# Convolution and two wide layers on one core: a lead-in with the band built four heads at a time, weights queued behind x, transposes by rows, first passes by bank

## The chip, the cores and the metric

The kernel runs on one core of a Trainium2 chip. The metric is device time in microseconds (us) of one execution; lower is better. Where the text speaks of "the span", it means the time from the first to the last instruction of the profiled execution.

## What is computed

The reference takes x of shape (2, 4096, 192) and does three things in a row, all in float32:

```python
# 1. causal convolution over 7 tokens; each of 8 heads has its own softmaxed taps, 24 features a head
w = exp(weight - max(weight)); w = w / (sum(w) + 1e-9)          # weight: (8, 7)
x = einsum('hk,bskhg->bshg', w, windows_of_7(x_padded)).reshape(8192, 192)
# 2. first layer: 192 -> 2048 -> 192, leaky ReLU
h = x @ w_in1;  x = maximum(0.01 * h, h) @ w_out1
# 3. second layer: 192 -> 2048 -> 192, a rational function of h
h = x @ w_in2
P = a0 + a1*h + a2*h**2 + a3*h**3
Q = 1 + |b0|*|h| + |b1|*h**2
out = (P / (Q + 1e-6)) @ w_out2
```

## The kernel before

The 8192 tokens are cut into 16 blocks of 512. In each block the 2048 hidden features are worked through in 8 *pairs* of two 128-row tiles, so that there are 128 pairs for either layer. Activations lie with features on partitions and the 512 tokens along the free dimension. Each operand of a matmul is split into a high and a low part in a reduced format, and each product is made of several passes: `up` (192 to 256 hidden rows) is 10 matmuls of 512 columns for a pair, and `down` (256 hidden rows to 192) is 10 as well.

**The order of the work is written out by hand.** Every engine runs `every_step(step, tail)`: `step(n)` for n from -10 (`LEAD` = 10) to 117, then a different tail for the last ten. Step n does pair n of the second layer and pair m0 = n + 10 of the first. On TensorE (PE) a usual step is `up(1, n)`, `up(0, m0)`, `down(1, n-2)`, `down(0, m0-1)`, 40 matmuls. At a few phases of the 8 steps of a block the step also has the convolution of a later block (`convolve`), the transposes of its result (`transpose_x`) or those of a finished block's output. For n below 0 there is no second-layer work; in these steps PE runs `up(0, m0)` and one `down(0, ...)`, and the other engines have time to split the weights.

**The ten steps ahead and what feeds them.** Weights come in 16 pieces (8 for each layer) into seven staging slots, `stage`, which are the buffers `pol`, `den` and `rec` before the second layer uses them. ScalarE (ACT) copies a piece to its high part (`split_hi`) and VectorE (DVE) subtracts to get the low part (`split_lo`). `split_with(m0)` says which pieces are split in which step. Pieces 0 and 1 are split in two column halves each (`split_hi_part`, `split_lo_part`), and their six DMAs are issued by ACT (`stage_part(act, ...)`) behind the exponential of the taps. SyncE (SP) issues the load of the taps, the loads of x of block 0, waits until those four halves have landed, and then issues pieces 2 to 4; it waits for the first convolution before it loads x of block 1 and goes on with the pieces. A piece k from 7 on waits for the low split that frees its slot.

**The convolution's band.** The convolution is a matmul with a band matrix for each head, built on DVE from the taps: the maximum, the subtraction, (exponential on ACT), a remainder mask `same`, `picked` (taps times mask, 392 elements a row), its sum `tap_cyc` in cyclic order, the sum of the taps, plus 1e-9, reciprocal, the product, and `band` in two halves of four heads. PE's `convolve(0)` waits for a half of the band before the first head of that half. Before it, PE does `warm(WARM_UP[0])`, that is 9 products of the identity with itself (two instructions each); 2 more stand behind the convolution and 2 behind the transposes.

**From the convolution to the first pair.** `copy_conv` moves the result out of PSUM, one half of the heads on ACT and one on DVE. `transpose_x` then makes 10 transposes: for each of five token tiles, one into bank 0 (features 0 to 127) and one into bank 1 (the last 128 features, of which 64 are used), and signals once, `s_xt`. `split_xt` on ACT copies the high part of bank 0 and then of bank 1; on DVE it subtracts for the low part of bank 0, then of bank 1. `up(0, 0)` goes bank by bank: five terms into the first, then five into the second, and waits, ahead of terms 0, 2 and 3 of the first bank, for the high part, the low part and the lower 64 rows of x (`xt_ready`). The same holds for `up(1, 0)`, which waits for the parts of the first layer's output (`x2_ready`), made by `split_x2` on ACT and DVE when `down(0, 7)` is done.

**The second layer's chain.** For pair n: `absolute`, `first_power` and `slope` on ACT, `polynomial` on DVE (two instructions; the second sets `s_pol`), `denominator` on GpSimd (POOL), `reciprocal` on ACT (a table function and a square), then `quotient_hi`, `product` and `residue` on DVE, and `quotient_lo` on POOL. PE's step n begins with a wait for `s_pol` to reach n, since `up(1, n)` overwrites the PSUM tensor h2 that the polynomial of pair n-1 reads. DVE and ACT do these in order, with the leaky ReLU and the split of pair m0 of the first layer among them.

Of the kernel before, what the change touches and what calls it, by code (L numbers as in the profile page):

```python
# [23 lines left out]
ALU = mybir.AluOpType  # L24
# [18 lines left out]
WARM_UP = (9, 2, 2)  # L43


def conv_mlp_mlp(nc: bass.Bass, x, weight, w_in1, w_out1, w_in2, w_out2, a, b, out):
# [23 lines left out]
    with ExitStack() as ctx:  # L70
# [34 lines left out]
        taps = sb("taps", [CROWS, H, K])  # L105
        tap_stat = sb("tap_stat", [CROWS, 2, H])
# [10 lines left out]
        same_tap = bass.AP(same_all.tensor, same_all.offset, [[2 * K - 1, CROWS], [0, H], [1, K], [1, K]])  # L117
        picked = out_tok[0:CROWS, :, :].rearrange("p a d -> p (a d)")[:, 0:H * K * K]
# [47 lines left out]
        s_tap = sem("tap_steps")  # L166
        s_inside = sem("inside_steps")
# [10 lines left out]
        s_conv_b = sem("conv_rest_copied_act")  # L178
        s_xt = sem("xt_in_psum")
# [144 lines left out]
        def _(sp):  # L324
# [107 lines left out]
        def _(act):  # L432
# [169 lines left out]
        def _(dve):  # L602
# [26 lines left out]
            def copy_conv(c):  # L629
# [4 lines left out]
            V.memset(one[:, :], 1.000001).then_inc(s_coef, 1)  # L634
            dve.wait_ge(s_taps, 16)
# [4 lines left out]
            dve.wait_ge(s_diagonal, 2)  # L640
            V.tensor_reduce(same[:, :], diagonals, op=ALU.max, axis=AX_X).then_inc(s_same, 1)
            dve.wait_ge(s_same, 1)
            dve.wait_ge(s_tap, 3)
            V.tensor_tensor(picked.rearrange("p (h j k) -> p h j k", h=H, j=K),
                            taps[:, :, :].unsqueeze(2).to_broadcast([CROWS, H, K, K]), same_tap,
                            ALU.mult).then_inc(s_tap, 1)
            V.tensor_reduce(tap_stat[:, 1, :], taps[:, :, :], op=ALU.add, axis=AX_X).then_inc(s_tap, 1)
            dve.wait_ge(s_tap, 4)
            V.tensor_reduce(tap_cyc[:, :, :].rearrange("p h j -> p (h j)"),
                            picked.rearrange("p (m k) -> p m k", k=K), op=ALU.add, axis=AX_X).then_inc(s_tap, 1)  # L650
            dve.wait_ge(s_tap, 5)
            V.tensor_scalar(tap_stat[:, 1, :], tap_stat[:, 1, :], 1e-9, None, ALU.add).then_inc(s_tap, 1)
            dve.wait_ge(s_tap, 7)
            V.reciprocal(tap_stat[:, 0, :], tap_stat[:, 1, :]).then_inc(s_tap, 1)
            dve.wait_ge(s_tap, 8)
            V.tensor_tensor(tap_cyc[:, :, :], tap_cyc[:, :, :],
                            tap_stat[:, 0, :].unsqueeze(2).to_broadcast([CROWS, H, K]), ALU.mult).then_inc(s_taps_ready, 1)
            dve.wait_ge(s_taps_ready, 1)
            dve.wait_ge(s_inside, 3)
            for half in range(2):  # L660
# [135 lines left out]
        def _(pe):  # L796
# [66 lines left out]
            def up(m, pair0, dst, ready, done):  # L863

                for half in range(2):
# [3 lines left out]
                    for j, (lhs, part) in enumerate(terms):  # L869
                        if half == 0:  # L870
                            ready(j)
# [235 lines left out]
```

## Time and profile before

| what | value |
|---|---|
| runs | 1269.49, 1269.6 and 1273.44 us; median 1269.6 |
| profiled execution: its own time | 1270.19 us |
| profiled execution: span | 1268.2 us |
| PE busy | 1244.5 us (98% of the span) |
| ACT busy | 1043.2 us (82%) |
| DVE busy | 1038.6 us (82%) |
| POOL busy | 612.0 us (48%) |
| chain that ended last, by engine | PE 92%, DVE 5%, ACT 1%, issue 1% |

The time of the execution is 2.0 us more than its span. "Busy" of PE counts matmuls that overlap; the profile models their ends. The chain is followed back from the last instruction to what released it at each step. The granted clock is the share of full speed that the throttle granted TensorE.

### The profile page before, as it was taken

What the parts mean: (1) busy time and instruction counts of PE and PEld (TensorE: products, weight loads), DVE (VectorE), ACT (ScalarE), POOL (GpSimd) and SP (SyncE); (2) the same over time, 40 slices, a digit from 0 to 9 for tenths busy, and PEclk for the clock granted to TensorE, in tenths of its full rate; (3) what the DMA queues carried; (4) which work ended last, traced back from release to release, by engine and by line L of the source; (5) the groups of instructions that cost most, each with busy time, mean ns of one, the idle gap of its engine ahead of it and who ended that gap; (6) DMA issues with size and microseconds to landing.
All of it is one profiled execution on the core that took longest, in us unless ns stands there. A gap on an engine that the chain in (4) does not pass through costs nothing.

```text
span 1268.2 us, 15041 instructions
## 1 busy us (share of the span) xinstructions
PE 1244.5 (98%) x5854; PEld 1033.2 (81%) x5854; DVE 1038.6 (82%) x907; ACT 1043.2 (82%) x1028; POOL 612.0 (48%) x269
## 2 busy tenths in 40 slices
PE   8999999999999999999999999999999999999977
PEld 7778888888888888888888888888888888878866
DVE  6668878888888878878888787888888888787898
ACT  6688888888888888888888888888888888888886
POOL 0035544545544554554554544454454455455575
PEclk9999999999999999999999999999999999999989
DMA  7200000000000000000000000000000000000000
GB/s 202 72 14 1 1 27 1 27 1 17 11 1 27 1 26 1 1 26 1 27 1 1 27 1 26 1 27 1 1 27 1 27 1 1 14 1 13 1 1 25
DMA packets 24131, 21.37 MB, mean 17 GB/s; under 512 B 1699, under 2 KB 22781, under 8 KB 24061
## 3 DMA queue, kind: packets, MB, share of 16 engines
q1 hardware_dynamic: 23453, 19.37, 5.5%
q10 hardware_dynamic: 608, 1.05, 0.3%
q8 instruction: 46, 0.75, 0.3%
q14 instruction: 24, 0.20, 0.1%
HBM read 14.12 MB, written 6.29 MB: 16 GB/s over the span
## 4 chain that ended last, share of the span: by engine, by line
PE 92%; DVE 5%; ACT 1%; issue 1%; POOL 0%; DMA 0%; POOLq 0%; DVEq 0%; ACTq 0%
PE h L872 44%; PE acc L882 9%; PE acc L889 9%; PE acc L896 9%; PE acc L897 9%; PE acc L883 9%; PE h L812 2%; DVE hi L690 1%; PE h L839 1%; DVE den L702 1%; DVE den L696 1%; DVE pol L708 1%; PE h L838 1%; PE h L826 0%; PE h L827 0%
## 5 line engine op out<-in xcount | busy, mean ns | idle before, releaser
L872 PE MATMUL h<-xs,wa 128*128 128x512 f32 x2520 | 605.8, 391 | 8.5 <-DVE pol L702 2.5
L394 POOL TENSOR_TENSOR den<-den,rec 128x1024 f32<-128x1024 f32 x123 | 296.5, 2411 | 634.1 <-DVE den L702 417.1
L872 PEld LDWEIGHTS h<-xs,wa 128*128 128x128 f32 x2520 | 472.4, 188 | 114.1 <-DVE pol L710 6.7
L399 POOL TENSOR_TENSOR lo<-den,rec 128x1024 fp32r<-128x1024 f32 x122 | 295.1, 2419 | 0.0
L690 DVE SCALAR_TENSOR_TENSOR hi<-pol,coef_a,rec 128x1024 fp32r<-128x1024 f32 x118 | 151.6, 1285 | 117.3 <-issue 75.0
L882 PE MATMUL acc<-hi,wb 128*128 128x512 f32 x496 | 197.7, 398 | 0.0
L896 PE MATMUL acc<-lo,wb 128*128 128x512 f32 x496 | 193.3, 390 | 2.6 <-POOL lo L399 2.6
L883 PE MATMUL acc<-hi,wb 128*128 128x512 f32 x496 | 193.5, 390 | 0.0
L474 ACT ACTIVATE rec<-h 128x1024 f32<-128x1024 f32 x123 | 126.3, 1027 | 81.6 <-PE h L872 81.6
L897 PE MATMUL acc<-lo,wb 128*128 128x512 f32 x496 | 193.1, 389 | 0.0
L716 DVE TENSOR_TENSOR lo<-h,hi 128x1024 fp32r<-128x1024 f32 x127 | 155.1, 1221 | 38.0 <-ACT hi L535 36.7
L708 DVE TENSOR_TENSOR pol<-pol,h 128x1024 f32<-128x1024 f32 x121 | 147.7, 1220 | 44.1 <-ACT pol L489 42.3
L531 ACT ACTIVATE h<-h 128x1024 f32<-128x1024 f32 x127 | 128.5, 1012 | 57.1 <-PE h L872 57.1
L495 ACT ACTIVATE rec<-den,one 128x1024 f32<-128x1024 f32 x123 | 141.5, 1151 | 41.2 <-POOL den L394 41.1
L696 DVE SCALAR_TENSOR_TENSOR den<-den,hi 128x1024 f32<-128x1024 f32 x125 | 153.2, 1226 | 4.3
L482 ACT ACTIVATE den<-rec,coef_b 128x1024 f32<-128x1024 f32 x123 | 153.4, 1247 | 3.8 <-POOL lo L399 0.8
L702 DVE SCALAR_TENSOR_TENSOR den<-pol,coef_a,den 128x1024 f32<-128x1024 f32 x118 | 151.6, 1285 | 4.1
L710 DVE SCALAR_TENSOR_TENSOR pol<-pol,coef_a,h 128x1024 f32<-128x1024 f32 x118 | 151.2, 1281 | 4.2
L889 PE MATMUL acc<-hi,wb 128*128 128x512 f32 x496 | 153.4, 390 | 0.4 <-DVE xs L683 0.3
L489 ACT ACTIVATE pol<-h,coef_a 128x1024 f32<-128x1024 f32 x121 | 145.1, 1199 | 0.4
L498 ACT ACTIVATE rec<-rec 128x1024 f32<-128x1024 f32 x125 | 132.7, 1062 | 4.0
L535 ACT ACTIVATE hi<-h 128x1024 fp32r<-128x1024 f32 x127 | 130.7, 1029 | 6.3 <-PE acc L897 2.4
(141 smaller groups left out, 1038.0 us busy)
## 6 DMA issues: line engine op xcount, KB each, us to landing
out<-out_tok SPq DMA_DIRECT2D x15, 384.0 KB, 2.8
spare<-in_x SPq DMA_DIRECT2D x16, 247.5 KB
rec<-in_moe_w_out SPq DMA_DIRECT2D x4, 384.0 KB, 8.0
spare<-in_x SPq DMA_DIRECT2D x16, 82.5 KB
spare<-in_x SPq DMA_DIRECT2D x16, 78.0 KB
pol<-in_moe_w_out SPq DMA_DIRECT2D x3, 384.0 KB, 7.4
den<-in_moe_w_in SPq DMA_DIRECT2D x2, 512.0 KB, 7.9
rec<-in_moe_w_in SPq DMA_DIRECT2D x4, 256.0 KB, 6.9
```

What stands on the lines that cost most here:

```text
L394: nc.gpsimd.tensor_tensor(den_of(n)[:, :], den_of(n)[:, :], rec_of(n)[:, :], ALU.mult).then_inc(s_den, 1)
L399: nc.gpsimd.tensor_tensor(lo2[n % 2][:, :], den_of(n)[:, :], rec_of(n)[:, :], ALU.mult).then_inc(s_lo2, 1)
L690: V.scalar_tensor_tensor(hi2[k][:, :], pol_3_all(n), coef_a[:, 0:1], rec_of(n)[:, :], ALU.add, ALU.mult).then_inc(s_hi2, 1)
L696: V.scalar_tensor_tensor(den_of(n)[:, :], den_of(n)[:, :], 1.000001, hi2[k][:, :].bitcast(F32), ALU.add, ALU.mult).then_inc(s_back, 1)
L702: V.scalar_tensor_tensor(den_of(n)[:, :], pol_3_all(n), coef_a[:, 0:1], den_of(n)[:, :], ALU.add, ALU.subtract).then_inc(s_res, 1)
L708: V.tensor_tensor(pol_of(n)[:, :], pol_of(n)[:, :], hidden_2_all(n), ALU.mult).then_inc(s_pol2, 1)
L872: last = T.matmul(dst[:, half, :], lhs, xs[m][:, part, :], start=(j == 0), stop=(j == 4))
L882: T.matmul(acc[m][:, 0, :], w_hi, hi[:, cols], start=first and half == 0, stop=False)
L883: T.matmul(acc[m][:, 0, :], w_lo, hi[:, cols], start=False, stop=False)
L889: T.matmul(acc[m][:, 1, :], wb[m][:, f, P:2 * P], hi[:, cols], start=first and half == 0, stop=False)
L896: T.matmul(acc[m][:, 0, :], w_hi, lo[:, cols], start=False, stop=stop)
L897: last = T.matmul(acc[m][:, 1, :], w_mix, lo[:, cols], start=False, stop=stop)
```

## The change

- **Band.** The taps' exponential goes into a new tensor `tap_exp` of eight columns, the eighth holding 1e-9, so that one sum gives the denominator and the separate addition is gone. `same` is computed ahead of the wait for the taps. `picked`, `tap_cyc`, the normalisation and `band` are each done for four heads, first all of them for heads 0 to 3, then for heads 4 to 7; the sum and the reciprocal are done once.
- **DMAs.** The six DMAs of pieces 0 and 1 are issued by SP straight behind the loads of x, and pieces 2 to 4 behind them with no wait between; ACT issues none.
- **Transposes.** `transpose_x` does the five transposes of bank 0 and signals `s_xt_top`, then those of bank 1 and signals `s_xt`; ACT's first copy waits for the former alone. This holds for all blocks.
- **First passes.** `up` for pair 0 of either layer and for pair 8 of the first goes term by term, each term into both banks.
- **Second layer's first pair.** `up(1, 0)` moves from the start of step 0 to step -1, behind `up(0, 9)` and ahead of `down(0, 8)`, and waits for nine of the first layer's low splits and not ten.
- **Warm-up.** 12 products ahead of the convolution and not 9, 2 behind it as before, none behind the transposes.
- **Splits.** The last piece is split in the step of m0 = 6 and not 7.

```diff
-WARM_UP = (9, 2, 2)
+WARM_UP = (12, 2)
...
+        tap_exp = sb("tap_exp", [CROWS, H, K + 1])
...
-            share = (1, 2, 2, 2, 2, 2, 1, 1)
+            share = (1, 2, 2, 2, 2, 2, 2)
...
             load_x(0)
-            for k in range(2):
-                for part in range(2):
-                    sp.wait_ge(s_part[k][part], 16 * (k + 1))
+            for part in range(2):
+                for k in range(2):
+                    stage_part(sp, k, part)
             for k in range(2, 5):
                 stage_weights(sp, k)
...
-            nc.scalar.activation(taps[:, :, :], taps[:, :, :], ACT.Exp).then_inc(s_tap, 1)
-            for part in range(2):
-                for k in range(2):
-                    stage_part(act, k, part)
+            nc.scalar.activation(tap_exp[:, :, 0:K], taps[:, :, :], ACT.Exp).then_inc(s_tap_exp, 1)
             nc.scalar.preload_act_table(ACT.Abs_reciprocal_sqrt)
...
             def split_xt(c):
+                act.wait_ge(s_xt_top, c + 1)
+                nc.scalar.activation(xs[0][:, 0, :], front_ps(c)[:, 0, ::-1], ACT.Copy).then_inc(s_xt_hi, 1)
                 act.wait_ge(s_xt, c + 1)
-                nc.scalar.activation(xs[0][:, 0, :], front_ps(c)[:, 0, ::-1], ACT.Copy).then_inc(s_xt_hi, 1)
...
+            def pick(half):
+                heads = slice(half * HEADS, (half + 1) * HEADS)
+                V.tensor_tensor(picked[:, heads], tap_exp[:, heads, 0:K].unsqueeze(2).to_broadcast([CROWS, HEADS, K, K]),
+                                same_tap, ALU.mult).then_inc(s_picked, 1)
...
+            pick(0)
+            V.tensor_reduce(tap_stat[:, 1, :], tap_exp[:, :, :], op=ALU.add, axis=AX_X).then_inc(s_tap_sum, 1)
+            cyclic(0)
+            dve.wait_ge(s_tap_sum, 1)
+            V.reciprocal(tap_stat[:, 0, :], tap_stat[:, 1, :]).then_inc(s_tap_rec, 1)
+            dve.wait_ge(s_tap_rec, 1)
+            norm_taps(0)
+            dve.wait_ge(s_inside, 3)
+            fill_band(0)
+            pick(1)
+            cyclic(1)
+            norm_taps(1)
+            fill_band(1)
...
-                for j, first in enumerate(CFIRST):
-                    cols = slice(COLS - CT - first, COLS - first)
-                    T.transpose(front_ps(c)[:, 0, cols], conv_sb[:, j, 0:P], eye[0:CT, 0:CT])
-                    last = T.transpose(front_ps(c)[:, 1, cols], conv_sb[:, j, D - P:D], eye[0:CT, 0:CT])
-                last.then_inc(s_xt, 1)
+                for bank, done in ((0, s_xt_top), (1, s_xt)):
+                    for j, first in enumerate(CFIRST):
+                        cols = slice(COLS - CT - first, COLS - first)
+                        rows = slice(0, P) if bank == 0 else slice(D - P, D)
+                        last = T.transpose(front_ps(c)[:, bank, cols], conv_sb[:, j, rows], eye[0:CT, 0:CT])
+                    last.then_inc(done, 1)
...
+                if pair0 == 0 or (m == 0 and pair0 == STEPS):
+                    for j in range(5):
+                        ready(j)
+                        for half in range(2):
+                            last = term(half, j)
...
-                if runs(n, PAIRS):
-                    if n == 0:
-                        pe.wait_ge(s_wlo, lo_done(PIECES + 4))
-                    wait(pe, s_pol, n)
-                    if n == 0:
-                        pe.wait_ge(s_lo1, LEAD)
-
-                    up(1, n, hidden_2(n), lambda j: x2_ready(n, j), s_h2)
+                def up_2(k0):
+                    up(1, k0, hidden_2(k0), lambda j: x2_ready(k0, j), s_h2)
+
+                if n > 0:
+                    pe.wait_ge(s_pol, n)
+                    up_2(n)
...
-                    if n == -LEAD:
-                        warm(WARM_UP[2])
...
+                if n == -1:
+                    pe.wait_ge(s_wlo, lo_done(PIECES + 4))
+                    pe.wait_ge(s_lo1, LEAD - 1)
+                    up_2(0)
                 if not alone:
                     down_1(LAG1)
```

## Rows read from the trace of the kernel before

**Rows 1.** Stretches: start:end, length, busy us of PE, PEld, DVE, ACT, POOL; clock, DMA share

```profile
7.77:13.50 5.73, 5.73 (x28) 5.49 (x29) 2.31 (x4) 3.00 (x4) 0.00 (x0) 1.00 0.48 145
...
16.14:52.19 36.05, 36.05 (x173) 30.18 (x174) 25.79 (x35) 29.13 (x34) 0.00 (x0) 1.00 0.69 168
52.19:80.94 28.75, 26.00 (x118) 19.90 (x116) 16.07 (x17) 18.50 (x19) 4.75 (x2) 1.00 0.05 14
...
90.16:1190.00 1099.84, 1098.67 (x5121) 912.04 (x5120) 912.61 (x775) 922.45 (x903) 551.34 (x231) 1.00 0.04 10
```

**Rows 2.** Chain of work that ended last, first 21 us: start, us, engine and line

```profile
4.77 0.47 DVE same L641
...
5.27 0.57 DVE out_tok L644
...
7.03 0.61 DVE band L662
...
7.77 3.50 PE acc L812 x16
...
13.38 0.17 PE acc L826
...
13.73 0.10 PE acc L826
...
15.30 0.70 DVE xs L672
...
20.24 2.27 PE acc L872 x10
```

**Rows 3.** Timeline of PE: start, us, operation, count, [idle before, releaser]

```profile
1.67 4.21 PE L802 MATMUL h<-eye 128*128 128x128 f32 x18 [1.67 <-POOL eye L375]
...
38.21 1.80 PE L812 MATMUL acc<-spare,band 110*104 110x120 f32 x16
...
52.19 0.61 PE L872 MATMUL h<-xs,wa 128*128 128x512 f32 x2
...
53.92 1.85 PE L872 MATMUL h<-xs,wa 128*128 128x512 f32 x7 [0.31 <-DVE xs L672]
...
63.78 4.82 PE L872 MATMUL h<-xs,wa 128*128 128x512 f32 x20 [0.77 <-issue]
...
71.21 4.86 PE L872 MATMUL h<-xs,wa 128*128 128x512 f32 x20 [0.34 <-DVE pol L710]
...
80.94 4.85 PE L872 MATMUL h<-xs,wa 128*128 128x512 f32 x20 [0.92 <-DVE pol L710]
```

**Rows 4.** Timeline of DVE, columns as rows 3

```profile
51.77 0.68 DVE L619 TENSOR_TENSOR wb<-pol,wb 128x512 fp32r<-128x512 f32 x1
...
60.59 0.69 DVE L683 TENSOR_TENSOR xs<-acc,fold 64x512 fp32r<-64x512 f32 x1
...
79.60 1.28 DVE L710 SCALAR_TENSOR_TENSOR pol<-pol,coef_a,h 128x1024 f32<-128x1024 f32 x1
...
88.39 1.28 DVE L710 SCALAR_TENSOR_TENSOR pol<-pol,coef_a,h 128x1024 f32<-128x1024 f32 x1
```

**Rows 5.** Stretches again, one microsecond of the DMA share, columns as rows 1

```profile
5.00:6.00 1.00, 0.88 (x5) 0.58 (x3) 0.97 (x4) 0.06 (x1) 0.00 (x0) 1.00 0.17 54
```

**Rows 6.** Timeline of SP's queue: start, us, DMA issued

```profile
2.06 0.43 SPq L331 DMA_DIRECT2D spare<-in_x  x1
```

**Rows 7.** DMA issues, first 130 us: tiles, queue, count, KB, median us to landing

```profile
pol<-in_moe_w_in ACTq DMA_DIRECT2D x2, 256.0 KB, 3.8
...
pol<-in_moe_w_in SPq DMA_DIRECT2D x1, 512.0 KB, 9.2
```

**Rows 8.** Timeline of ACT, columns as rows 3

```profile
9.51 1.15 ACT L450 ACTIVATE wa<-pol 128x512 fp32r<-128x512 f32 x2
...
66.45 1.03 ACT L474 ACTIVATE rec<-h 128x1024 f32<-128x1024 f32 x1 [4.03 <-PE h L872]
...
72.22 1.16 ACT L495 ACTIVATE rec<-den,one 128x1024 f32<-128x1024 f32 x1 [0.54 <-POOL den L394]
```

More of the change, by code:

```diff
@@ L166, in conv_mlp_mlp @@
         s_tap = sem("tap_steps")
+        s_tap_exp = sem("tap_exp_steps")
+        s_tap_sum = sem("tap_sum_ready")
+        s_tap_rec = sem("tap_sum_reciprocal")
+        s_picked = sem("taps_picked")
+        s_cyc = sem("taps_in_cyclic_order")
         s_inside = sem("inside_steps")
@@ L178, in conv_mlp_mlp @@
         s_conv_b = sem("conv_rest_copied_act")
+        s_xt_top = sem("xt_top_rows_in_psum")
         s_xt = sem("xt_in_psum")
@@ L634, in _ @@
             V.memset(one[:, :], 1.000001).then_inc(s_coef, 1)
+            V.memset(tap_exp[:, :, K:K + 1], 1e-9).then_inc(s_tap_exp, 1)
+            dve.wait_ge(s_diagonal, 2)
+            V.tensor_reduce(same[:, :], diagonals, op=ALU.max, axis=AX_X).then_inc(s_same, 1)
             dve.wait_ge(s_taps, 16)
@@ L639, in _ @@
                             ALU.subtract).then_inc(s_tap, 1)
[L640 to L660, printed above, removed]
-                heads = slice(half * HEADS, (half + 1) * HEADS)
+            def pick(half):
+                heads = slice(half * HEADS, (half + 1) * HEADS)
+                V.tensor_tensor(picked[:, heads], tap_exp[:, heads, 0:K].unsqueeze(2).to_broadcast([CROWS, HEADS, K, K]),
+                                same_tap, ALU.mult).then_inc(s_picked, 1)
@@ new lines, in cyclic, with norm_taps @@
+            def cyclic(half):
+                heads = slice(half * HEADS, (half + 1) * HEADS)
+                dve.wait_ge(s_picked, half + 1)
+                V.tensor_reduce(tap_cyc[:, heads, :].rearrange("p h j -> p (h j)"),
+                                picked[:, heads].rearrange("p h j k -> p (h j) k"),
+                                op=ALU.add, axis=AX_X).then_inc(s_cyc, 1)
+            def norm_taps(half):
+                heads = slice(half * HEADS, (half + 1) * HEADS)
+                dve.wait_ge(s_cyc, half + 1)
+                V.tensor_tensor(tap_cyc[:, heads, :], tap_cyc[:, heads, :],
+                                tap_stat[:, 0, heads].unsqueeze(2).to_broadcast([CROWS, HEADS, K]),
+                                ALU.mult).then_inc(s_taps_ready, 1)
@@ L662, in _, with fill_band @@
+            def fill_band(half):
+                heads = slice(half * HEADS, (half + 1) * HEADS)
+                dve.wait_ge(s_taps_ready, half + 1)
                 V.tensor_tensor(band[:, heads, :].rearrange("p h (m j) -> p h m j", j=K),
@@ L863, in up, with term @@
             def up(m, pair0, dst, ready, done):
-                for half in range(2):
+                def term(half, j):
                     f = 2 * (pair0 % STEPS) + half
-                    w = [wa[m][:, j, f * P:(f + 1) * P] for j in range(4)]
-                    terms = [(w[0], 0), (w[1], 0), (w[0], 1), (w[2], 2), (w[3], 2)]
-                    for j, (lhs, part) in enumerate(terms):
-                        if half == 0:
-                            ready(j)
-                        last = T.matmul(dst[:, half, :], lhs, xs[m][:, part, :], start=(j == 0), stop=(j == 4))
+                    w = [wa[m][:, i, f * P:(f + 1) * P] for i in range(4)]
+                    lhs, part = ((w[0], 0), (w[1], 0), (w[0], 1), (w[2], 2), (w[3], 2))[j]
+                    return T.matmul(dst[:, half, :], lhs, xs[m][:, part, :], start=(j == 0), stop=(j == 4))
+                if pair0 == 0 or (m == 0 and pair0 == STEPS):
[3 more added lines that the diff above has]
+                            last = term(half, j)
+                else:
+                    for half in range(2):
+                        for j in range(5):
+                            if half == 0:
+                                ready(j)
+                            last = term(half, j)
                 last.then_inc(done, 1)
```

7 lines of the change are left out of this document (5 added, 2 removed).

## The prediction, made before the change was run

> **What bounds the kernel now.** First come the stretches [rows 1]: from 90.16 us to 1190 PE is busy 1098.67 of 1099.84 us. At most 1.2 us is to be had there, so whatever the transposes by rows do to later blocks is worth nothing I can count. What is left is the lead-in. Between 16.14 and 52.19 PE is never idle; between 52.19 and 80.94 it is busy 26.00 of 28.75 us. The rest is the stretch before 16.14, where the chain of waits [rows 2] shows what sets the start: taps, DVE making the band (to 7.64), the convolution (7.77 to 11.27), copies, ten transposes, then the low part of x, ready at 16.00, with which PE goes on at 16.14. The timeline of PE [rows 3] shows the stalls of 52 to 81, and where its level of clock changes. Anything that starts PE's full work earlier, or takes a stall out of 52 to 81, moves the whole remainder, since nothing else holds it.
>
> One unit is used throughout: ten matmuls of 512 columns take 2.27 us, as in the last row of [rows 2]. That row is pair 2 and starts where pair 1 ends, at 20.24; so pair 0 ended at 17.97.
>
> **TensorE's level.** The granted clock reads 1.00 even from 7.77 to 13.50 [rows 1], but the instructions say otherwise: sixteen of the convolution take 3.50 us there and 1.64 (1.80 with the last one's drain) at 38.21 [rows 2, 3], and a transpose takes 0.17 us at 13.38 and 0.10 at 13.73 [rows 2]. So PE worked at the lower level (1.2 GHz) up to about 13.5 and at the upper (2.4 GHz) after. Before the rise it had been busy without a break worth naming since 7.77; before that lay 4.21 us of warm-up and 1.9 us of idleness.
>
> **The band.** The subtraction of the taps ends at 4.77 and `same` (0.47) follows [rows 2]; it moves ahead of the taps' landing, where DVE is idle, so the chain goes by ACT's exponential instead. That is done between 4.8 and 5.27, when `picked` started; I take 5.07. `picked` takes 0.57 us for 392 elements [rows 2]. Half of it costs between 0.29 (nothing fixed) and 0.57 (all fixed). DVE's 1.28 for 1024 elements and 0.68 for 512 [rows 4] give 0.08 fixed and 0.31 for the half; with something for small instructions I take 0.36, or 0.27 from start to start with the next. Between the starts of `picked` and of the band, 1.76 us before, lay two such instructions of 0.48 from start to start and four small ones, 0.2 each on average; three of these stay. My sum by starts: `picked` 5.09, sum 5.36, `tap_cyc` 5.49, reciprocal 5.76, product 6.00, band 6.22 to 6.80. PE can begin at 6.94, not 7.77. The second half goes the same way with the fixed part paid once more for each step: `picked` 6.72, `tap_cyc` 7.10, product 7.48, band 7.72 to 8.30, so PE's heads 4 to 7 may begin at 8.44. Were all of it fixed, the first half would be 0.5 and the second 1.0 later.
>
> **Warm-up.** Eighteen instructions from 1.67 end at 5.88 [rows 3]; six more at 0.23 make it 7.3 with the drain, which the next may overlap, so that it starts at about 6.94. The warm-up so reaches the band and leaves no idle stretch on PE. Before, the rise came 5.7 us after the start of unbroken work at 7.77; if it takes as long from 1.67, it comes at 7.4. Heads 0 to 3 are then done before 8.44, and so they are if it comes at 6 or at 8, and heads 4 to 7 take 0.82 (half of 1.64): the convolution ends near 9.3, against 11.27.
>
> **DMAs.** The DMA share falls to 0.17 between 5 and 6 us [rows 5]: taps and x have landed. SP has issued its last load of x at 2.5 [rows 6]; with the next issues right behind, weights move from there. Landing takes 3.8 us for such a piece [rows 7], so the first halves are there at 6.3 to 7.3; the upper bound is the crowded 9.2 [rows 7], 11.7 us. ACT, with no DMAs to issue, splits the two parts by 8.5 at the latest, not at 9.51 to 10.66 [rows 8]. All of it hides behind the convolution. If the crowded figure held, ACT and DVE would hand over the first weights at 13.0, 1.5 us later than PE wants them below. SP's other work: pieces 2 to 4 go out at 6 to 8 rather than 11.3, x of block 1 at 9.4; then pieces 5 and on at about 11.7. The low splits that free slots move with PE, and PE has more than 4 us of slack to them in 16 to 52, where it never waits [rows 1].
>
> **Copies, transposes, first pair.** The copies of 480 columns take about DVE's 0.68 for 512 [rows 4], so transposes start at 10.11, at 0.09 each. Bank 0 is in PSUM at 10.71, and ACT copies 512 columns in 0.6 (two in 1.15 [rows 8]), from 10.75 to 11.35; PE starts terms 0 and 1 at 11.49, with four matmuls (0.91). DVE's low part is ready at 12.07, in time for term 2; the lower rows at 12.80, 0.1 late for term 3, which starts at 12.94. Four matmuls and the drain remain: pair 0 ends at 14.09, against 17.97. **Early part: -3.88 us.** The warm-up taken out behind the transposes lay in time in which PE waited for ACT: it costs nothing, as long as the clock stays up in a gap under 0.5 us.
>
> **52 to 81.** (a) Pair 8: `up(0, 8)` starts at 52.19, stops for the two parts of x, and has seven matmuls left at 53.92 [rows 3]: it ends 1.16 us later than ten in a row would. The last weights' split (DVE until 52.45 [rows 4]) moves one step ahead, where DVE idles, the transposes' first bank comes 0.45 sooner, and term by term PE asks for the parts 0.9 and 1.36 after its start: no stall. -1.16. If ACT and DVE were no sooner, going term by term would still cover 0.8 of it.
> (b) Before, PE then stood still ahead of 63.78 (0.77), 71.21 (0.34) and 80.94 (0.92) [rows 3]. In new times, counted from the same 52.19, PE runs up 8, down 7, up 9, up_2(0), down 8, up 10, down 9 without a stop: 52.19 + 7 x 2.27 = 68.1. `up_2(0)` starts at 59.0; the low parts of its input, ready at 61.28 [rows 4], come 1.16 sooner, at 60.1, and term 3 asks at 60.4. The wait for nine splits is long past.
> (c) Step 1 adds three blocks and the convolution (1.64 and 0.05 about it): ready for step 2 at 76.6. What does it wait for? The polynomial of pair 1. From `absolute(0)` at 66.45 to its end at 80.88 [rows 4, 8] the chain takes 14.4 us. It now starts at 61.45, but ACT, strictly in order, first takes the leaky ReLU and split of pair 10, whose `up` ends at 66.0 (two instructions of 1.03 [rows 8]), and then the table function, at 68.0: 6.55 us after `absolute` and not 5.77 (72.22 - 66.45). So 15.2 us, to 76.65; PE starts at 76.8, against 80.94. **-4.15 us**, (a) included. What was late is level within 0.2 us.
> (d) Next: the chain needs 8.79 us a step (79.60 to 88.39 [rows 4]) against PE's 9.07 (4 x 2.27), so the wait of step 3 is met with 0.3 to spare, as before, and the lead lasts.
>
> Moving `up_2(0)` ahead delays `down(0, 8)` by 2.27 us relative to its neighbours, whose hi and lo are held for that long; the buffers of pair 10 are asked for at 66, so nothing queues behind it.
>
> **Sum.** -3.88 - 4.15 = -8.03. From the profiled execution's 1270.19 (span 1268.2 and 2.0 around it) that is 1262.2; it stood 0.6 over the median of 1269.6, from which it would be 1261.6. I take 1261.9.
>
> **The rivals.**
> *The clock rises no sooner than before* (13.5). Then the convolution runs from 6.94 to 10.44, bank 0 is transposed at 12.15, pair 0 ends at 15.71: -2.26 instead of -3.88, 1263.5. For it: 4.21 us of warm-up did not raise the clock before. Against: there was a 1.9 us gap behind that, now closed. 0.12.
> *The clock falls back between convolution and first pair.* PE is then idle or transposing from 9.7 to 11.5. It would have to be busy anew, up to 5.7 us at half speed, 2.9 lost: -5.1, 1264.8. Against: the rise at 13.5 came in the middle of transposes [rows 2]. 0.08.
> By *TensorE: Matmul & The Clock Gate*, Part 4, in the Trainium skill, transposes don't count as the array being busy; by that rule this fall is likelier, and the trace of before speaks against it, since its clock rose there.
> *The middle gives back half.* ACT's order (leaky before table function), or a stall at steps 2 and 3, costs 2.1 of the 4.15: 1264.0. Its margins in (c) and (d) are 0.2 and 0.3 us. 0.12.
> *The early start is lost again.* Weights late for PE's earlier steps, or SP's single queue crowded so that the first halves land at 11.7 or later: the middle alone stays, 1265.8 to 1266. PE's slack in 16 to 52 speaks against. 0.05.
> *Slower.* The loop slips: the chain of (d), started in another order, settles above 9.07 us a step. Each of some 114 steps pays; it decides from 9.14, where it eats the 8 us, and 9.2 makes 1276. It would need 0.35 us a step more, and no instruction of a usual step is changed. 0.03.
>
> **Numbers.** The forecast's own case has 0.60 and a range of 1260.5 to 1263. The range from 1260.3 to 1265.0 takes in the clock's two cases and the half-returned middle, and leaves out about 1 in 10. Within 0.3% (3.8 us, about what this measurement can tell from no change): only the early part lost, and some of the noise, 0.07. Slower 0.03; faster 0.90.
>
> **What would show it.** Band 0 ready near 6.8; conv matmuls of heads 4 to 7 at 0.10 apart, ending near 9.3; PE's first pair starting at 11.5 with at most one wait of 0.1; no wait of PE between there and step 2, except under 0.3 us; the step 2 `up` 8 us sooner than 80.94, near 72.9. Wrong, if the convolution still takes 0.22 an instruction, if ACT's first split waits for a DMA beyond 9, or if PE waits for `s_pol` by over half a microsecond at steps 2 or 3.

## The result, and the profile after

| | median | lowest to highest | runs | ratio of the means to the kernel before (95% interval) |
|---|---|---|---|---|
| changed kernel | 1265.2 us | 1262.34 to 1266.42 | 6 | 0.9953 (0.994 to 0.9967) |
| kernel before, beside it | 1269.76 us | 1268.74 to 1273.44 | 6 | |
| changed kernel, a second time | 1262.1 us | 1261.84 to 1262.26 | 4 | 0.9944 (0.993 to 0.9957) |
| kernel before, beside that | 1269.09 us | 1267.95 to 1271.33 | 9 | |

The change makes the kernel faster by 0.5%, or 0.6% in the repeat. The forecast was 1261.9, 8.0 us less than before. The first measurement shows 4.6 us less by the medians (5.9 by the means), and its median of 1265.2 lies 0.2 above the range's upper end of 1265.0; the repeat, at 1262.1, lies near the middle of the range. One execution of one later kernel (`before_fill`) ran in a slow state, at 1718 us, and its ratio leaves that one out. The profiled execution of the first measurement was its slowest, 1266.42 us with a span of 1264.7.

The timeline of PE in that execution (start, us, operation, count, idle before and releaser):

```profile
7.39 2.22 PE L842 MATMUL acc<-spare,band 110*104 110x120 f32 x16 [0.52 <-DMA spare<-in_x]
...
10.80 1.11 PE L858 MATMUL acc<-eye,spare 104*128 104x104 f32 x10 [0.73 <-ACT spare L462]
...
31.73 2.56 PE L900 MATMUL h<-xs,wa 128*128 128x512 f32 x10 [1.00 <-DVE lo L746]
...
50.82 2.43 PE L900 MATMUL h<-xs,wa 128*128 128x512 f32 x10
...
75.30 4.83 PE L900 MATMUL h<-xs,wa 128*128 128x512 f32 x20
```

The row at 75.30 is the `up` of step 2, which was at 80.94 [rows 3]: 5.64 us of lead where 8.0 were forecast. The row at 50.82 is pair 8, at 52.19 before. It now runs through, ten in one row, where [rows 3] have it in pieces. The whole span, though, is smaller by only 3.5 us, so that some 2.1 of the 5.64 went after step 2. And there is a new row: PE idle for 1.00 us ahead of 31.73, in a stretch where PE never waited before [rows 1].

The stretches of the same execution (columns as rows 1) show what came after. From 52 to 77 PE is busy throughout; after 1200 the granted clock is down twice:

```profile
52.00:77.00 25.00, 25.00 (x119) 20.65 (x118) 15.59 (x14) 20.19 (x21) 6.45 (x3) 1.00 0.06 18
1200.00:1205.00 5.00, 2.42 (x11) 1.67 (x10) 4.54 (x5) 4.22 (x5) 4.35 (x2) 0.95 0.00 0
1205.00:1210.00 5.00, 4.33 (x11) 2.93 (x10) 4.93 (x5) 3.88 (x4) 4.24 (x2) 0.50 0.00 0
1210.00:1215.00 5.00, 5.00 (x20) 4.05 (x20) 3.14 (x3) 3.33 (x4) 1.46 (x2) 0.86 0.00 0
1215.00:1220.00 5.00, 3.02 (x15) 2.48 (x14) 4.86 (x4) 4.93 (x6) 3.74 (x2) 0.82 0.00 0
1220.00:1225.00 5.00, 5.00 (x21) 4.71 (x21) 4.92 (x5) 3.46 (x4) 4.65 (x2) 0.50 0.01 3
```

In the kernel before it was down once, for some 7 us:

```profile
1210.00:1215.00 5.00, 3.32 (x9) 2.42 (x10) 4.89 (x5) 4.44 (x4) 3.58 (x3) 0.67 0.00 0
1215.00:1220.00 5.00, 5.00 (x16) 3.89 (x16) 3.97 (x4) 2.42 (x3) 1.38 (x2) 0.65 0.00 0
```

The tail, from its first waiting `up` to the end, took 64.48 us before (1203.72 to 1268.2) and takes 66.81 here (1197.89 to 1264.7). That is 2.3 us more, which accounts for the 2.1. The tail's instructions are the same in both kernels.

The first 17 us are best read in the chain (start, us, engine and line), here of what led to pair 1's first weights:

```profile
3.55 6.08 DMA pol<-in_moe_w_in
...
9.65 0.63 ACT wa L458
10.29 0.47 ACT spare L462
...
10.80 0.68 PE acc L858 x5
...
11.50 0.61 ACT xs L592
...
12.25 2.63 PE h L900 x10
```

A DMA issued at 3.55 lands at 9.63. ACT, in order, stands at the split that waits for it (L458) and only then copies the convolution (L462), on which the transposes wait. In [rows 2] there is no such transfer: there ACT was done with these splits at 10.66 [rows 8] and the convolution ended at 11.27. The two waits of ACT for the first weights (timeline):

```profile
8.44 0.63 ACT L458 ACTIVATE wa<-pol 128x512 fp32r<-128x512 f32 x1 [2.05 <-DMA pol<-in_moe_w_in]
9.65 0.63 ACT L458 ACTIVATE wa<-pol 128x512 fp32r<-128x512 f32 x1 [0.58 <-DMA pol<-in_moe_w_in]
```

DVE's band (timeline, columns as before) came as worked out, within 0.2 us:

```profile
5.19 0.36 DVE L653 TENSOR_TENSOR out_tok<-tap_exp,same 110x196 f32<-110x196 f32 x1 [0.39 <-ACT tap_exp L468]
...
6.38 0.60 DVE L676 TENSOR_TENSOR band<-tap_cyc,fold 110x420 f32<-110x420 f32 x1
...
7.90 0.60 DVE L676 TENSOR_TENSOR band<-tap_cyc,fold 110x420 f32<-110x420 f32 x1
```

But PE did not start on it: the row at 7.39 above waits for x.

### The profile page after: what moved, and what is told of

The parts are those of the page before. It is cut to its first block, busy times and chain, and to the rows that moved or that the text cites. A ratio compares the mean times of both kernels' runs of the same rounds, so it can differ in the third digit from the quotient of the medians.

```text
span 1264.7 us, 15047 instructions
## 1 busy us (share of the span) xinstructions
PE 1244.1 (98%) x5856; PEld 1033.8 (82%) x5856; DVE 1039.3 (82%) x910; ACT 1044.9 (83%) x1028; POOL 611.5 (48%) x269
## 4 chain that ended last, share of the span: by engine, by line
PE 92%; DVE 3%; ACT 2%; DMA 2%; issue 1%; SPq 0%; POOLq 0%; POOL 0%; DVEq 0%; ACTq 0%
PE h L900 44%; PE acc L922 9%; PE acc L929 9%; PE acc L923 9%; PE acc L936 9%; PE acc L937 9%; PE h L842 2%; DMA rec<-in_moe_w_in 1%; PE h L858 1%; PE h L870 1%; DVE hi L720 1%; PE h L869 1%; DMA pol<-in_moe_w_in 0%; DVE den L732 0%; DVE den L726 0%
## 5 line engine op out<-in xcount | busy, mean ns | idle before, releaser
L746 DVE TENSOR_TENSOR lo<-h,hi 128x1024 fp32r<-128x1024 f32 x127 | 155.0, 1221 | 33.6 <-ACT hi L540 32.3
L536 ACT ACTIVATE h<-h 128x1024 f32<-128x1024 f32 x127 | 128.5, 1012 | 53.7 <-PE h L900 53.7
## 6 DMA issues: line engine op xcount, KB each, us to landing
rec<-in_moe_w_out SPq DMA_DIRECT2D x4, 384.0 KB, 13.1
den<-in_moe_w_in SPq DMA_DIRECT2D x2, 512.0 KB, 12.2
```

The source lines that it names most:

```text
L746: V.tensor_tensor(lo1[k][:, :], hidden_1_all(m - LEAD), hi1[k][:, :].bitcast(F32), ALU.subtract).then_inc(s_lo1, 1)
```

## The experiments

All numbers of "step 2" are the start of the `up` of step 2 in the profiled execution (80.94 before, 75.30 in the changed kernel's first profile), of "pair 8" the first matmul of the first layer's pair 8 (52.19 and 50.82). They leave the tail out, which the times do not. The kernels were timed in several batches, each with the kernel before beside it, whose median was 1269.1 to 1270.1; differences in time under 1 us between kernels of different batches carry little by themselves.

### The two parts apart

`early_only` takes the middle part back out of the changed kernel:

```diff
-            share = (1, 2, 2, 2, 2, 2, 2)
+            share = (1, 2, 2, 2, 2, 2, 1, 1)
...
-                for bank, done in ((0, s_xt_top), (1, s_xt)):
+                if c == 0:
+                    for bank, done in ((0, s_xt_top), (1, s_xt)):
...
+                else:
...
-                if pair0 == 0 or (m == 0 and pair0 == STEPS):
+                if m == 0 and pair0 == 0:
...
+                if n == 0:
+                    pe.wait_ge(s_wlo, lo_done(PIECES + 4))
+                    pe.wait_ge(s_lo1, LEAD)
...
+                if n >= 0:
+                    up_2(n)
...
-                if n == -1:
-                    pe.wait_ge(s_wlo, lo_done(PIECES + 4))
-                    pe.wait_ge(s_lo1, LEAD - 1)
-                    up_2(0)
```

> The changed kernel with the middle part undone (second layer's first pair back in step 0, the last piece split in the step of m0 = 7, pair 8 and the second layer's pair 0 bank by bank, transposes by rows only for block 0). Theory (the early and the middle part add up): pair 8's first matmul starts at 50.8 us as in the changed kernel, the second layer's step 2 at 79.6 (80.94 less 1.4), so 1.4 us faster than before, apart from what the clock does at the end. Rival (the early part was eaten by something that the middle part brings): pair 8 starts at 49 and step 2 at 77.8.

`middle_only` is the kernel before with just the middle part: the same edits, the other way round. (Where these two kernels alternate the transposes, ACT's first copy waits for the last one of bank 0, which is one transpose sooner than in the kernel before.)

> The kernel before with the middle part alone (second layer's first pair moved, last piece one step sooner, pair 8 and the second layer's pair 0 term by term, transposes by rows from block 1 on). Theory: pair 8 starts at 52.19 as before and step 2 at 76.8, not 80.94: 4.1 us faster. Rival (the middle gives back half): step 2 at 78.8, 2.1 us faster.

The timeline of PE in the former and in the latter:

```profile
48.91 0.61 PE L908 MATMUL h<-xs,wa 128*128 128x512 f32 x2
49.80 0.50 PE L908 MATMUL h<-xs,wa 128*128 128x512 f32 x1 [0.29 <-DVE xs L699]
...
77.59 4.84 PE L908 MATMUL h<-xs,wa 128*128 128x512 f32 x20 [0.94 <-DVE pol L740]
```

```profile
51.39 2.43 PE L880 MATMUL h<-xs,wa 128*128 128x512 f32 x10
...
75.87 4.84 PE L880 MATMUL h<-xs,wa 128*128 128x512 f32 x20
```

From pair 8 to step 2 the middle part alone takes 24.48 us where the kernel before takes 28.75: 4.27 less (4.15 forecast), and 1265.3 us (ratio 0.9967, 0.9954 to 0.9981). Against the expectation, which counts from pair 8 at 52.19, step 2 was even 0.9 earlier, since in this execution TensorE's clock rose at least 1.3 us sooner, by luck: its transposes already took 0.09 us each from 12.2 on, which they did only from 13.5 on in the kernel before. `early_only` has pair 8 at 48.91, where its theory said 50.8 and the rival 49. The rival's number came, and step 2 at 77.59 for its 77.8, but hardly for its reason: up to pair 8 the two kernels do the same work in the same order but for the last piece's split and block 1's transposes, which both come after the place of the stall. That pointed to the stall near 31 in the first profile being a matter of that execution, which the next run tests. Its time was 1267.22 us (0.9985, 0.9976 to 0.9995), in two heaps, 1266.4 to 1267.7 and 1269.05 to 1269.2. By the ratio that is 1.9 us, where step 2 came 3.35 us sooner than in the profile before; that profile's lead-in was one of the slower ones, as `before_fill` below shows.

### The same kernel once more

> The changed kernel once more, for a second profile. Up to 45 us the run early_only had the same instructions, but no stall of TensorE near 31 us. Theory (how fast the weights land differs from execution to execution): a second profile can show pair 8 starting anywhere between 48.7 and 50.9. Rival (something in the changed kernel makes the stall): pair 8 again at 50.8 with 1.0 us of idleness ahead of the matmuls near 31.7.

```profile
12.26 4.91 PE L900 MATMUL h<-xs,wa 128*128 128x512 f32 x20 [0.33 <-ACT xs L592]
...
30.61 2.43 PE L900 MATMUL h<-xs,wa 128*128 128x512 f32 x10
...
49.13 2.43 PE L900 MATMUL h<-xs,wa 128*128 128x512 f32 x10
...
73.66 4.85 PE L900 MATMUL h<-xs,wa 128*128 128x512 f32 x20
```

No stall at 30.61; pair 8 at 49.13, step 2 at 73.66, a lead of 7.28 us. The rival is out. Pair 0 starts within 0.01 us of the first profile. The time is 1262.1, 0.2 over the forecast. What differs is when weights land: in the first profile ACT waited for them at a piece of the second half of the first layer's w_out, in the second it did not.

```profile
25.07 0.85 ACT L452 ACTIVATE wb<-rec 128x768 fp32r<-128x768 f32 x1 [0.19 <-DMA rec<-in_moe_w_out]
27.59 0.85 ACT L452 ACTIVATE wb<-pol 128x768 fp32r<-128x768 f32 x1 [1.67 <-DMA pol<-in_moe_w_out]
28.34 1.01 ACT L536 ACTIVATE h<-h 128x1024 f32<-128x1024 f32 x1
```

These rows are ACT's timeline in the first profile. The split at 27.59 waits 1.67 us for its transfer, the leaky ReLU (L536) is behind it, and behind that the low split L746, for which PE waits at 31.73. The same happened once more, to a smaller amount, in the row of PE that starts at 40.36 and takes 5.14 us for twenty matmuls, against 4.70 in the second profile. The two cost 1.29 and 0.44 us.

### Which queue the first weights go by

`dma_on_act` is the changed kernel with

```diff
-            for part in range(2):
-                for k in range(2):
-                    stage_part(sp, k, part)
+            for k in range(2):
+                for part in range(2):
+                    sp.wait_ge(s_part[k][part], 16 * (k + 1))
...
             nc.scalar.activation(tap_exp[:, :, 0:K], taps[:, :, :], ACT.Exp).then_inc(s_tap_exp, 1)
+            for part in range(2):
+                for k in range(2):
+                    stage_part(act, k, part)
```

> The changed kernel with the six DMAs of pieces 0 and 1 issued by ScalarE again, and SyncE waiting for them before pieces 2 to 4. Theory (the weights crowd x's load and each other on the DMA engines): x lands before 6.5 us and the convolution starts at about 7.0 instead of 7.39, but ScalarE's two splits run only from 9.5 to 10.7, its copy of the convolution after them, and pair 0 starts at 12.9 instead of 12.25. The DMA engines finish at 38 us in either case, so the pieces of layer 2 come no later than in the changed kernel, and TensorE's 1.4 us stall near 31 is gone or under 0.5: pair 8 starts at 50.1 to 50.8. Rival (one queue is the faster way for the early part): pair 8 starts at 52 or later.

The convolution started at 7.09, on the band and not on x, and pair 0 at 12.99, both near the theory. Then neither theory nor rival held: pair 8 at 51.35, step 2 at 75.86, 2.2 us behind the changed kernel's second profile. The timeline and the stretches say why:

```profile
11.58 1.08 PE L861 MATMUL acc<-eye,spare 104*128 104x104 f32 x10 [1.54 <-DVE spare L640]
...
12.99 6.38 PE L903 MATMUL h<-xs,wa 128*128 128x512 f32 x20 [0.33 <-ACT xs L595]
```

```profile
13.00:14.50 1.50, 1.50 (x4) 1.21 (x5) 1.44 (x3) 1.48 (x3) 0.00 (x0) 0.54 0.96 325
14.50:16.00 1.50, 1.50 (x5) 1.11 (x5) 1.41 (x3) 0.98 (x2) 0.00 (x0) 0.50 1.07 309
```

Twenty matmuls take 6.38 us, not 4.9. PE had been idle from 10.04 to 11.58 and then only transposed, and the granted clock was at 0.50 from about 13.1 to 16.5 us. This is the forecast's second rival, in another kernel: priced at 2.9 us, it costs 1.5. There was no stall near 31. The time, 1264.49, is 2.4 over the changed kernel's repeat.

### x of block 1 later

`x1_later` issues pieces 5 to 8 ahead of x of block 1 and the coefficients:

```diff
+            for k in range(5, 9):
+                stage_weights(sp, k)
             sp.wait_ge(s_conv, 1)
             sp.wait_ge(s_zero, 2)
             load_x(1)
...
-            for k in range(5, 2 * PIECES):
+            for k in range(9, 2 * PIECES):
```

> The changed kernel with x of block 1 and the two coefficient loads issued behind piece 8 instead of ahead of piece 5. Theory (the weights' landing, by bandwidth, delays ScalarE and so makes TensorE wait near 31 us): 0.4 MB fewer stand ahead of pieces 5 to 8, at 160 to 200 GB/s about 2 us; the stall of 1.4 us ahead of the matmuls at 31.7 goes, and pair 8 starts at 49.0 to 49.4 instead of 50.8: 1.4 to 1.8 us faster than the changed kernel. Rival (SyncE's waits for slots set the landing, not the bandwidth): pair 8 stays at 50.8.

No stall, pair 8 at 49.53, 1262.37 us. Beside the first profile that fits the theory, beside the second (49.13 without the edit) it confirms nothing. The 0.40 by which it is later than that one was there at pair 0 (12.67), ahead of anything that the edit touches; from there to pair 8 both took the same time. It shows no gain over that execution.

### The copy ahead of the split

`copy_first`:

```diff
             split_hi_part(0, 0)
-            split_hi_part(1, 0)
             copy_conv(0)
+            split_hi_part(1, 0)
             split_xt(0)
...
-            split_lo_part(0, 0)
             copy_conv(0)
+            split_lo_part(0, 0)
             split_lo_part(1, 0)
```

> The changed kernel with ScalarE copying the convolution's result ahead of the high split of piece 1's first half, and VectorE doing so ahead of its first low split. Theory (ScalarE, in order, waits for a transfer at 9.65 while the convolution's result is there at about 9.4): transposes start at 10.1 instead of 10.80, pair 0 at 11.5 instead of 12.25: 0.7 us faster than the changed kernel in the lead-in. Rival (the missing split is then late for the matmuls themselves): pair 0 starts at 11.5, but TensorE waits at its fourth term, and pair 1 starts no sooner than 14.2.

```profile
10.43 1.08 PE L858 MATMUL acc<-eye,spare 104*128 104x104 f32 x10 [0.39 <-DVE spare L637]
...
11.85 4.88 PE L900 MATMUL h<-xs,wa 128*128 128x512 f32 x20 [0.33 <-ACT xs L592]
```

The wait is now on DVE's copy, which starts when the convolution ends, at 9.6. Pair 0 starts 0.4 us sooner, not 0.7, and runs without a stop. Step 2 at 73.26 keeps the 0.4. The time, 1262.86 (1261.91 to 1265.17), hides it, because the tail varies more than that.

### The clock in the tail

`tail_fill` puts 18 products of the identity with zeros, added to the second layer's open sum, into the longest idle stretch of the tail:

```diff
-                    down(1, k0, hi2[k], lo2[k], lambda: pe.wait_ge(s_lo2, k0 + 1), s_acc2)
+                    def lo_there():
+                        if k0 == TAIL:
+                            pe.wait_ge(s_zeros, 1)
+                            for _ in range(18):
+                                T.matmul(acc[1][:, 0, 0:P], eye[:, :], zeros[:, :], start=False, stop=False,
+                                         skip_group_check=True)
+                        pe.wait_ge(s_lo2, k0 + 1)
...
+                    down(1, k0, hi2[k], lo2[k], lo_there, s_acc2)
```

> The changed kernel with 18 products of the identity with zeros, added to the open sum of the second layer, in TensorE's 2.6 us of idleness ahead of the low half of pair 118 (about 1204 us). Nothing is left out. Theory (that idleness brings the clock down in the tail, for 6 to 14 us by the execution, and takes 3 to 6 us of span): the granted clock stays 1.00 through 1204 to 1216, and the time falls by 2 to 3 us against the changed kernel, to 1262.5 or less. Rival (products with zeros don't hold the clock, or it falls for another reason): the clock reads 0.5 after 1205 as before, and the time stays at 1265.

The stretches of this kernel around the place, to be held against those of the changed kernel above:

```profile
1200.00:1205.00 5.00, 5.00 (x42) 4.73 (x40) 4.89 (x5) 4.19 (x5) 3.59 (x3) 1.00 0.00 0
1205.00:1210.00 5.00, 4.70 (x21) 3.66 (x20) 4.93 (x5) 4.22 (x5) 4.10 (x2) 1.00 0.00 0
1210.00:1215.00 5.00, 3.33 (x15) 2.13 (x14) 4.93 (x5) 4.97 (x6) 4.43 (x2) 1.00 0.01 3
```

The clock stays at 1.00. The time is 1260.47 us, and five runs lie within 0.8 us: 4.7 us below the changed kernel's first measurement and 1.6 below its repeat, where the theory had 2 to 3. `before_fill` is the same edit on the kernel before:

> The kernel before with the same 18 products with zeros in the tail as tail_fill, and nothing else changed. Theory (the tail's clock is a matter of its own, and the lead-in's change is worth the 7.3 us by which step 2 began sooner in two of the profiles): the clock stays at 1.00 in the tail, the time is 1266.5 to 1267.8, and tail_fill's 1260.5 is 6.5 to 7.3 below it. Rival (the change also alters the tail): the time is 1264 or less, so that the lead-in's change is worth less than 4 us.

It takes 1267.37 us (0.9974 of before, 0.9963 to 0.9984). 1260.47 against 1267.37 is the lead-in's change without the tail's clock: 6.9 us. The two were timed in different batches, but their profiles agree behind the lead-in: from the tail's first waiting `up` to the end they take 62.38 us (`tail_fill`) and 62.34 (`before_fill`), and from step 2 to the end 1185.01 and 1185.11. So, with the fill, the change does not alter the tail. Without the fill the same stretch of the tail took 63.81 (the repeat), 64.48 (before) and 66.81 us (the first profile): the falls cost 1.4 to 4.4 us. The profile also shows that the kernel before could be lucky in its lead-in:

```profile
7.77 1.86 PE L816 MATMUL acc<-spare,band 110*104 110x120 f32 x16 [1.90 <-DVE band L666]
```

This is the convolution at 0.10 us an instruction, starting at the same 7.77 as in [rows 2], where it took 3.50; and step 2 came at 79.69, 1.25 us sooner. So the change is worth 5.9 us of step 2 against this execution of the kernel before, and 7.1 to 7.3 against the one of [rows 3]; the 6.9 of the medians lies between.

This execution also has what `dma_on_act` had, PE idle for 1.49 us and ten transposes behind it, with two warm-up products ahead of the idleness and, unlike there, two more behind the transposes:

```profile
9.46 0.62 PE L806 MATMUL h<-eye 128*128 128x128 f32 x4
11.57 0.28 PE L830 MATMUL acc<-eye,spare 104*128 104x104 f32 x1 [1.49 <-DVE spare L635]
...
12.50 0.63 PE L806 MATMUL h<-eye 128*128 128x128 f32 x4
...
14.89 4.12 PE L876 MATMUL h<-xs,wa 128*128 128x512 f32 x17 [0.31 <-DVE xs L676]
```

Here the granted clock stays at 1.00 and the seventeen matmuls run at full pace. Whether the two products at 12.50, which the change takes out, made the difference, no run here tests.

### What the pieces of the early part are worth

These three run on top of `tail_fill` (step 2 at 73.79, 1260.47 us). `warm9_fill` has `WARM_UP = (9, 2)`; `whole_fill` does the taps' steps for eight heads at once; `pair0_fill` has block 0's transposes alternating and the condition `if (m == 1 and pair0 == 0) or (m == 0 and pair0 == STEPS)` for going term by term.

> tail_fill with 9 warm-up products ahead of the convolution and not 12. Theory (the warm-up without a gap is what brings the clock up before the convolution): TensorE idles from 5.9 to 7.2, the convolution runs at 0.22 us an instruction for at least a part, ends at 9.7 to 10.8, and step 2 begins 0.3 to 1.5 us later than tail_fill's 73.79. Rival (the clock is up by 7.2 in any case): step 2 within 0.3 of 73.8.

```profile
7.33 3.50 PE L846 MATMUL acc<-spare,band 110*104 110x120 f32 x16 [1.46 <-DMA spare<-in_x]
...
13.08 4.91 PE L904 MATMUL h<-xs,wa 128*128 128x512 f32 x20 [0.33 <-ACT xs L596]
```

The convolution is back at 3.50 us, step 2 at 74.44, the time 1261.27: three products of warm-up are worth some 0.65 us by step 2, in those executions in which the clock would not be up anyway.

> tail_fill with the taps' steps for all eight heads at a time, as before (only the band itself in two halves), but with the new order, the ninth-column sum and no separate addition. Theory (halving is worth nothing: x lands at 7.2 and ScalarE's copy waits for a transfer till 9.7): first half of the band at 7.3 instead of 7.0, second half at 7.9 instead of 8.4, the convolution ends 0.2 to 0.4 sooner, and pair 0 still starts at 12.2 to 12.5. Rival (as predicted, halving starts the convolution 0.4 us sooner and that reaches pair 0): pair 0 starts 0.4 later.

The whole band is there by 8.0, PE starts at 7.65, released by the band, the convolution ends at 9.5 (9.6 with halves), and pair 0 starts at 12.32, against 12.47: halving is worth nothing here, where x comes at 7.3 to 7.6 and ACT's copy waits for a transfer. Step 2 is at 74.34, but with a stall of 0.40 for late weights near 31, and the time 1261.09; whether the 0.6 is the execution's or the edit's these runs don't tell.

> tail_fill with block 0's transposes alternating between the banks and pair 0 of the first layer bank by bank, as before; block 1 and pair 8 stay as changed. Theory (each hides a piece of the chain to pair 0): ScalarE's first copy starts 0.45 us later and TensorE waits 0.9 to 1.0 us in pair 0 besides, so that pair 1 starts 1.1 to 1.4 us later and step 2 at 74.9 to 75.2. Rival (what bounds pair 0 is the weights' landing): step 2 within 0.3 us of 73.8.

```profile
14.21 4.10 PE L912 MATMUL h<-xs,wa 128*128 128x512 f32 x17 [0.31 <-DVE xs L706]
...
74.77 4.84 PE L912 MATMUL h<-xs,wa 128*128 128x512 f32 x20
```

Pair 0 is in pieces again, step 2 at 74.77, 0.98 us later, the time 1261.68, 1.2 more. The theory's 1.1 to 1.4 is just missed, its mechanism is there.

### Together

`all_three` is `copy_first`, `x1_later` and `tail_fill` in one.

> The changed kernel with x of block 1 behind piece 8, ScalarE's copy first, and the products with zeros in the tail. If all three theories hold: pair 0 at 11.5, pair 8 at 48.2, no fall of the clock near 1205: 1259.0 to 1260.5. If only the tail holds: 1262.5. If none: 1265.

It takes 1259.92 us (0.9927, 0.9915 to 0.994; five runs within 0.2 us), the fastest of this study, with pair 8 at 48.72 and step 2 at 73.21. That is 0.55 us less than `tail_fill`, the amount by which step 2 is sooner.

## Why the prediction was right, and where it was off

**The middle part: right in mechanism and size.** -4.15 was forecast; from pair 8 to step 2 the runs show -4.27 (`middle_only` and the first profile) and -4.22 (the second). (a) Pair 8 runs in one row. (b) The seven blocks follow without a stop: 52 to 77 is fully busy. (c) The chain from `absolute(0)` to the end of pair 1's polynomial was to take 15.2 us; it took 15.07, from 60.17 to 75.24, and ended 0.06 before PE's `up` at 75.30:

```profile
60.17 1.03 ACT L479 ACTIVATE rec<-h 128x1024 f32<-128x1024 f32 x1 [0.28 <-PE h L900]
...
73.96 1.28 DVE L740 SCALAR_TENSOR_TENSOR pol<-pol,coef_a,h 128x1024 f32<-128x1024 f32 x1
```

(d) From 75.3 to 90 PE is busy without a break, so the next steps wait for nothing.

**The band and the warm-up: right times, wrong link.** Band halves were due at 6.80 and 8.30 and were there at 6.98 and 8.50. The clock was up in time: sixteen instructions took 2.22 us with the wait for the second half among them, not 3.50. But PE could not begin at 6.94, because x had not landed; I had read the DMA share of 0.17 [rows 5] as "x is there by 6", which held only as long as nothing was queued behind it. With SP issuing weights on its heels x came at 7.2 to 7.4 in the two profiles of the changed kernel (up to 7.6 in others); in `dma_on_act` it was there before the band. It cost next to nothing, since heads 4 to 7 wait for the band's second half in any case; and by `whole_fill` the halves themselves bring nothing.

**The DMAs: the term that was mis-sized.** "Landing takes 3.8 us for such a piece, so the first halves are there at 6.3 to 7.3": the ACT splits waited until 8.44 and 9.65. By the prediction's own sign, "if ACT's first split waits for a DMA beyond 9", the first split passed and the second did not. The page of the DMA issues in the first profile has

```profile
pol<-in_moe_w_in SPq DMA_DIRECT2D x2, 256.0 KB, 6.2
```

against 3.8 in [rows 7]. The prediction did bound this from above, at 11.7, and placed the loss at the matmuls; it missed that ACT takes these splits *ahead of* the copy that the transposes need. So the early part is not -3.88 but -3.10 us (pair 2's `up` starts at 16.97 and not at 20.07). `copy_first` gives 0.4 of the missing 0.8 back; the rest is the convolution's end at 9.6 for 9.3 and the waits that hang on it.

**The slack of 16 to 52.** "PE has more than 4 us of slack" was wrong as a promise. In the two profiles the early lead was 3.10 at pair 2 in one and 3.06 in the other; at pair 8 it was 1.37 and 3.06. The fourth rival, whose first branch was weights late for PE's earlier steps, at 0.05, took 1.7 us in the one execution and nothing in the other. Of the nine other profiles of kernels whose SP issues early, one more had it (`whole_fill`, 0.40). Why the transfers of one execution land 2 us later than another's is open.

**What the sum left out.** It took the tail as fixed. In the tail the clock falls after PE's 2.6 us of idleness, for a time that differs by execution: once in the profile before, twice in the first one after (2.3 us more), once in the repeat. With that taken out on both sides the change is worth 6.9 us, of 8.0 forecast; 0.8 of the missing 1.1 is the early part's, and the rest is within what the kernel before varies in its own lead-in. The tail's part in the timed runs shows in their spread: fifteen runs of the kernel before lie within 5.4 us, and ten of it with the fill, from the same batch, within 1.7; six of the changed kernel within 4.1, and five with the fill within 0.8, though four of the repeat lie within 0.4 without it. The first six runs of the changed kernel had a mean granted clock of 0.992 to 0.997, the four of the repeat 0.997 to 0.999, so that longer falls are the likely reason why the first measurement is 3.1 us above the repeat; only one of the six was profiled, and why they should be longer is open. That the repeat came within 0.2 of the forecast is in part luck: it had a short fall in the tail, where the sum had the longer one of the profile before, and that made up for most of what the early part lacked.

**The rivals.** The first (the clock no sooner up) did not happen in either profile of the changed kernel, but did in the one with 9 products. The second (falls back between convolution and first pair) happened in `dma_on_act`. How wide the margin is stays open: the changed kernel leaves PE idle for 0.7 us and then transposing, `x1_later` for 1.1, `dma_on_act` for 1.5, and of these only the last had the fall, but `before_fill` had 1.5 us as well and no fall. The Trainium skill says in *TensorE: Matmul & The Clock Gate*, Part 4, that the full clock does not engage for transposes, since they don't count as busy in the same way. The fall in `dma_on_act` is in keeping with that, the kernel before, whose clock rose amid its transposes (0.17 us each, then 0.10), is not; no run here tests the rule by itself. The middle did not give back half, and the loop did not slip: from step 2 to the tail's first wait it took 1122.59 us, and 1122.78 before.

## What to carry to other kernels

- When DMAs are issued earlier on a busy queue, take their landing from rows in which the queue is as full as it will be, and ask what stands *behind* the instruction that waits for them on its engine, in program order: the loss here was a copy queued behind a split, not the weights themselves.
- A forecast of a lead-in can be held against one instant in the trace (here the `up` of step 2), which is good to 0.1 us, when the time of the whole is not. A second profile of the same kernel is worth having before a stall is blamed on the change: here the first had 1.7 us of stalls that the second had not.
- If one stretch elsewhere makes the times scatter, fill it in both kernels and compare those: 18 products with zeros turned 1265.2 or 1262.1 against 1269.6 into 1260.5 against 1267.4.

## What the runs showed of the hardware

- In the tail PE was idle for 2.6 us behind dense work, and the granted clock fell to 0.50 between 0.1 and 2.5 us after work had begun again, for 3.4 us (the repeat) to 6.8 us (before; the first profile, which had a second fall of the same length). The cost to the kernel was 1.4 to 4.4 us. With 18 products with zeros in that gap it stayed at 1.00, in either kernel.
- In `dma_on_act`, 1.5 us of idleness and ten transposes were followed by a fall, for some 3.4 us. In `before_fill`, 1.5 us of idleness, ten transposes and two products were not, and neither were 0.7 to 1.1 us of idleness and ten transposes in other runs.
- With 9 warm-up products and 1.5 to 1.9 us of idleness behind them, the same sixteen instructions of the convolution took 3.50 us in some executions (before, `middle_only`, `warm9_fill`) and 1.86 in another (`before_fill`); the granted clock reads 1.00 in all of them, so that the level has to be read from the instructions' lengths there.
- The same program's weights, for the split of ACT at 27.59 in one profile and 25.54 in the other, landed some 2 us apart in two executions, with the same mean DMA rate over 12 to 48 us (182 and 183 GB/s).
